# Routing most of the tokens before the last group's GLU has finished, in a fused attention, GLU and expert kernel

## The edit

`LASTC` = 2 groups (the last pair) are routed after the first block as before; the other 22 (`EARLY`) are routed inside round 12, by new steps in a list of its own (`DRAIN_STEPS`). Since the last pair isn't known then, each expert gets a region of the list with room for all 256 tokens of it (`regions`, `bases`); the list grows from 52 to 68 columns. Round 13 has its own list too (`LAST_STEPS`), with transposes, logits and norms of each group by itself. The list's 24 matmuls are divided: 12 in rounds 12 and 13, 12 in the second block. `column_i` says in which columns each unit lies, since the units in use no longer follow each other in the list. The first unit is always expert 0's, so its weights are loaded without knowing the routing: SP starts when the last attention products are done, into tiles (`raw`) that share memory with attention's A, RK, cs and masks; six of the pieces are split in round 12, the others after the list. Later units' weights come in four transfers in place of two.

```diff
...
-NSUB = NTILE * ROWS // P
+LASTC = U
+EARLY = NU - LASTC
+NREG = ((EARLY * P + NE * LASTC * P) + NE * (UNIT - 1)) // UNIT
+NSUB = NREG * UNIT // P
...
+DRAIN_STEPS = [
+ ("glu", "norm", 0), ("fin", "out", 8), ("glu", "scale", 0), ("fin", "out", 9), ("fin", "out", 10), ("glu", "turn_in", 0), ("fin", "out", 11),
+ ("fin", "square", 0), ("fin", "square", 1), ("fin", "norms", 0), ("fin", "tables", 0),
+ *gates(0, 1), ("fin", "route", 0), *gates(2, 3), ("fin", "logits", 0), ("fin", "scores", 0), *gates(4), ("fin", "scores", 1), *gates(5, 6, 7),
+ ("fin", "ranks", 0), ("fin", "slots", 0), *gates(8), *gates(9, 10, 11), ("fin", "slots", 1), ("fin", "exps", 0), ("fin", "halves", 0),
+ *[("finA", "out", x) for x in range(6)], ("fin", "hots", 0), ("fin", "shares", 0), ("fin", "list", 0), ("finA", "out", 6), ("finA", "out", 7), ("fin", "pieces", 0),
+]
+LAST_STEPS = [
+ ("fin", "square_one", 0), ("fin", "norm_one", 0), ("fin", "out", 8), ("fin", "route_one", 0), ("fin", "out", 9), ("fin", "logits_one", 0), ("fin", "out", 10), ("fin", "out", 11),
+ ("fin", "list", 1), ("fin", "square_one", 1), ("fin", "route_one", 1), ("fin", "list", 2), ("fin", "norm_one", 1), ("fin", "logits_one", 1),
+]
...
+  first_weights = [x[:, :, :].rearrange("p k f -> p (k f)") for x in (wg_hi, wg_lo, wv_hi, wv_lo)]
+  w1_hi, w1_lo, w2_hi, w2_lo = ([x[:, 0:KC * F2]] for x in first_weights)
+  raw_tiles = [sb(top, f"raw{i}", [P, KC * F2]) for i in range(2)]
+  raw = [[t[:, h * KC * F2 // 2:(h + 1) * KC * F2 // 2] for t in raw_tiles for h in range(2)]]
+  hot_quot = w2_hi[0][:, 0:NU * NSUB].rearrange("p (t c) -> p t c", t=NU)
+  hot_rem = w2_lo[0][:, 0:NU * P].rearrange("p (t c) -> p t c", t=NU)
...
+   q, second = p % W1P, p >= W1P
...
+   part, at = (2 + q // 3, q % 3) if second else (q % 2, q // 2)
+   return (raw[v][part][:, at * SIZE:(at + 1) * SIZE], hi[v][:, q * SIZE:(q + 1) * SIZE], lo[v][:, q * SIZE:(q + 1) * SIZE])
+  def load_weights(sp, e, v):
+   for h in range(2):
+    sp.dma_start(raw[v][h].rearrange("p (k f) -> p k f", k=KC),
+       w1[e, :, h * SIZE:(h + 1) * SIZE].rearrange("o (k p) f -> p (o k) f", p=P)).then_inc(w1_in[v], 16)
+   for h in range(2):
+    sp.dma_start(raw[v][2 + h].rearrange("p (f d) -> p f d", f=NF2 // 2),
+       w2[e, h * F2 // 2:(h + 1) * F2 // 2, :].rearrange("o (f p) d -> p (o f) d", p=P)).then_inc(w2_in[v], 16)
...
+     sp.wait_ge(sm["y_ready"], NU + CREDIT)
+     sp.wait_ge(sm["kv_ready"], NU + CREDIT)
+     load_weights(sp, slice(0, 1), 0)
+     sp.wait_ge(sm["shares_ready"], 1)
+     sp.dma_start(xd[0:EARLY * P, HD:XW].rearrange("(t p) o -> p t o", p=P), share).then_inc(shares_stored, 16)
...
+       elif step == "tables":
+        g.memset(ones, 1.0).then_inc(tables_ready, 1)
+        g.iota(count[:, :], [[1, P]], base=0, channel_multiplier=0, allow_small_or_imprecise_dtypes=True).then_inc(tables_ready, 1)
+        g.iota(weight8[:, :], [[-1, NE]], base=NE, channel_multiplier=0, allow_small_or_imprecise_dtypes=True).then_inc(tables_ready, 1)
+        g.iota(token[:, :], [[P, NU]], base=-NTOK, channel_multiplier=1, allow_small_or_imprecise_dtypes=True).then_inc(tables_ready, 1)
...
+       elif (step, x) == ("scores", 0):
+        dve.wait_ge(sm["lg_copied"], e + 1 + ONE)
+        dve.wait_ge(sm["norms_ready"], 1)
+        then(w.tensor_scalar(nrm[:, 0:EARLY], nrm[:, 0:EARLY], 1e-6, None, ALU.add))
+        then(w.reciprocal(rnrm, nrm[:, 0:EARLY]))
...
+        then(w.tensor_tensor(lgs, logit[:, 0:EARLY, :], over_experts(rnrm), ALU.mult))
+        then(w.tensor_scalar(lgs, lgs, rtau[:, :], None, ALU.mult))
+        then(w.tensor_reduce(mx, lgs, AX.X, ALU.max))
...
+        dve.wait_ge(tables_ready, 4)
+        then(w.tensor_tensor(eq, lgs, over_experts(mx), ALU.is_equal))
+        then(w.tensor_tensor(cand, eq, over_tokens(weight8), ALU.mult))
+        then(w.tensor_reduce(cmx, cand, AX.X, ALU.max))
+        then(w.tensor_tensor(hot, cand, over_experts(cmx), ALU.is_equal))
+        assert scored == N_HOT
+        then(w.tensor_tensor(diff, lgs, over_experts(mx), ALU.subtract))
...
+       elif (step, x) == ("slots", 0):
+        then(w.memset(keep, 1.0))
+        then(w.memset(keep[:, :, 0:1], 0.0))
+        then(w.memset(one8, 1.0))
+        dve.wait_ge(sm["ranks_ready"], 1)
+        run = lambda x: x.rearrange("p e t -> p (e t)")
+        then(w.tensor_copy(tot, totals.rearrange("p (t e) -> p e t", e=NE)))
+        then(w.tensor_tensor_scan(run(inc), run(keep), run(tot), 0.0, ALU.mult, ALU.add))
+        then(w.tensor_copy(seen[:, :], inc[:, :, EARLY - 1]))
+        then(w.tensor_scalar(regions[:, :], inc[:, :, EARLY - 1], float(1.0 / UNIT),
+        LASTC * P / UNIT + (UNIT - 1) / UNIT - (UNIT - 1) / (2 * UNIT), ALU.mult, ALU.add))
+        then(w.tensor_scalar(regions[:, :], regions[:, :], ROUND, -ROUND, ALU.add, ALU.add))
+        then(w.tensor_tensor_scan(ends, one8, regions[:, :], 0.0, ALU.mult, ALU.add))
+        then(w.tensor_tensor(bases[:, :], ends, regions[:, :], ALU.subtract))
+        then(w.tensor_scalar(bases[:, :], bases[:, :], float(UNIT), -1.0, ALU.mult, ALU.add))
...
+        then(w.tensor_tensor(inc, inc, tot, ALU.subtract))
+        then(w.tensor_tensor(rank, pR.rearrange("p (t e) -> p t e", e=NE), inc.rearrange("p e t -> p t e"), ALU.add))
+        then(w.tensor_tensor(rank, rank, over_tokens(bases), ALU.add))
+        then(w.tensor_tensor(rank, rank, hot, ALU.mult))
...
+        then(w.tensor_tensor(bases[:, :], bases[:, :], seen[:, :], ALU.add))
+        then(w.tensor_scalar(quot, slot, 1.0 / P, -(P - 1) / (2 * P), ALU.mult, ALU.add))
+        then(w.tensor_scalar(quot, quot, ROUND, -ROUND, ALU.add, ALU.add))
+        then(w.scalar_tensor_tensor(out=rem, in0=quot, scalar=-float(P), in1=slot, op0=ALU.mult, op1=ALU.add))
+       elif step == "hots":
+        dve.wait_ge(sm["gv_ready"], NP * NF)
+        for t in range(EARLY):
+        w.tensor_scalar(hot_rem[:, t, :], count[:, :], rem[:, t:t + 1], None, ALU.is_equal).then_inc(hots_ready, 1)
+        w.tensor_scalar(hot_quot[:, t, :], count[:, 0:NSUB], quot[:, t:t + 1], token[:, t:t + 1],
+        ALU.is_equal, ALU.mult).then_inc(hots_ready, 1)
...
+        dve.wait_ge(sm["exps_ready"], 1)
+        then(w.tensor_reduce(esum, ex, AX.X, ALU.add))
+        then(w.tensor_scalar(esum, esum, 1e-9, None, ALU.add))
+        w.reciprocal(share, esum[:, :, None].to_broadcast([P, EARLY, XW - HD])).then_inc(sm["shares_ready"], 1)
...
+        for p in range(W1P):
+        dve.wait_ge(w_hi_ready, p + 1)
+        whole, hi, lo = piece(p, 0)
+        w.tensor_tensor(lo, whole, hi.bitcast(F32), ALU.subtract).then_inc(w_lo_ready, 1)
...
+       elif step == "norms":
+        s.activation(nrm[:, 0:EARLY], ssq2[:, 0:EARLY], ACT.Sqrt).then_inc(sm["norms_ready"], 1)
+       elif step == "exps":
+        act.wait_ge(sm["score_step"], N_DIFF)
+        s.activation(ex, diff, ACT.Exp).then_inc(sm["exps_ready"], 1)
...
+        for p in range(W1P):
+        if p == 0:
+        act.wait_ge(w1_in[0], 32)
+        whole, hi, _ = piece(p, 0)
+        s.activation(hi, whole, ACT.Copy).then_inc(w_hi_ready, 1)
...
+        act.wait_ge(sm["x2_ready"], e * U + s_ + 1 + ONE)
+        s.activation(unused, x2[s_][:, :], ACT.Square, accum_out=ssq2[:, e * U + s_:e * U + s_ + 1]).then_inc(sm["ssq2_ready"], 1)
...
+        s.activation(nrm[:, t:t + 1], ssq2[:, t:t + 1], ACT.Sqrt).then_inc(nrm_ready, 1)
...
+        s_ = x
+        pe.wait_ge(sm["to_copied"], e * U)
+        pe.wait_ge(sm["x2_ready"], e * U + s_ + 1 + ONE)
+        for kk in range(KC):
...
+        ins.then_inc(sm["to_ready"], 1)
...
+        pe.wait_ge(sm["state_ready"], NU + ONE)
+        pe.wait_ge(sm["to_copied"], e * U + s_ + 1)
...
+        ins = mm.matmul(pG[1][at, s_ * NE:(s_ + 1) * NE], x2T[:, kk, s_ * P + j * BLOCK:s_ * P + (j + 1) * BLOCK],
...
+        pe.wait_ge(sm["x_ready"], NU + ONE)
+        pe.wait_ge(sm["score_step"], N_HOT)
+        picked = flat(im_t[1], EARLY * NE)
+        mm.matmul(pR, upto[:, :], picked, start=True, stop=True)
+        mm.matmul(totals, ones, picked, start=True, stop=True).then_inc(sm["ranks_ready"], 1)
+       elif step == "list":
+        pe.wait_ge(sm["state_ready"], NU + ONE)
+        for t in range(x * LISTED, (x + 1) * LISTED):
+        pe.wait_ge(hots_ready, 2 * (t + 1))
+        mm.matmul(listed, hot_rem[:, t, :], hot_quot[:, t, :], start=(t == 0), stop=False)
...
+     g.memset(zrow[:, :], 0.0).then_inc(sm["r_const"], 1)
...
      pool.dma_start(xd[NTOK:NTOK + 1, :], zrow[:, :]).then_inc(sm["zero_stored"], 16)
-     pool.wait_ge(sm["r_step"], n_quot_hot)
-     g.tensor_tensor(hot_quot[:, :, :], hot_quot[:, :, :].bitcast(F32), token[:, :, None].to_broadcast([P, NU, NSUB]),
-        ALU.mult).then_inc(sm["quot_ready"], 1)
+     for u in range(U):
+      pool.wait_ge(x2_stored[u], NP * 16)
...
+     pool.wait_ge(shares_stored, 16)
      pool.wait_ge(sm["gate_stored"], 16)
      pool.wait_ge(sm["r_step"], n_listed)
...
+     def columns(n):
```

(84 more changed lines are left out.)

265 lines of the change are left out of this document (132 added, 133 removed).

## What the kernel has to compute

```
...
S_re, S_im = (new_re + kv, new_im)                       # a decayed state per head
y[:, :, t] = einsum('bhd,bhde->bhe', q[:, :, t], S_re)
...
xn = x / rms * rms_g
return (silu(xn @ w_gate) * (xn @ w_val)) @ w_out         # 384 -> 1536 -> 384
...
logits = xn @ en.T / tau                                  # cosine with 8 expert names
expert_idx = argmax(logits, axis=1)
for e in range(E):
    mask = expert_idx == e
    h = maximum(x[mask] @ w1[e], 0)                       # 384 -> 1024
    out[mask] = gate_w[mask, None] * (h @ w2[e])          # 1024 -> 384
```

## The kernel as it stood

| | |
|---|---|
| median of the runs | 1264.04 us |
| the profiled execution's own time | 1262.22 us |
| its span | 1260.5 us |
| PE, DVE, ACT, POOL busy | 93%, 64%, 49%, 28% of the span |
| mean granted clock of TensorE | 0.98 |

### Profiler output for the unedited kernel

One profiled execution on the slowest core, in us unless ns is written; L12 is line 12 of the kernel. 1 busy time (PEld: TensorE's weight loads), 2 busy tenths in 40 slices (PEclk: granted clock), 3 DMA queues, 4 the chain that ended last, 5 costly groups with the idle time before them and its releaser, 6 DMA issues. The chain is left out here.

```text
span 1260.5 us, 46228 instructions
## 1 busy us (share of the span) xinstructions
PE 1168.7 (93%) x20003; PEld 1022.5 (81%) x20003; DVE 803.5 (64%) x1551; ACT 619.5 (49%) x1322; POOL 354.3 (28%) x345
## 2 busy tenths in 40 slices
PE   1777899999999999999999999999978999999996
PEld 0456879798887969797887979797958999999996
DVE  5886968676777767677777777363136555545553
ACT  4756464564647464655636474534213344433442
POOL 7141342332406061333315060300003222222222
PEclk9879999999999999999999999999988999999998
DMA  6222321210303030210203020000007633333411
GB/s 163 65 64 40 102 49 31 47 34 5 77 3 78 4 65 15 46 35 22 59 3 78 3 52 4 22 9 9 8 15 249 215 103 101 139 138 132 135 38 31
DMA packets 153380, 78.35 MB, mean 62 GB/s; under 512 B 130715, under 2 KB 144571, under 8 KB 153200
## 3 DMA queue, kind: packets, MB, share of 16 engines
q1 hardware_dynamic: 144800, 59.04, 17.7%
q0 software_dynamic: 4384, 11.88, 3.2%
q10 hardware_dynamic: 4016, 4.73, 1.2%
HBM read 66.15 MB, written 11.06 MB: 61 GB/s over the span
## 5 line engine op out<-in xcount | busy, mean ns | idle before, releaser
L969 PE MATMUL pO<-wo_sb,hid 128*128 128x384 f32 x576 | 204.4, 493 | 1.9 <-issue 1.3
L773 ACT ACTIVATE silu<-pGV 128x256 f32<-128x256 f32 x144 | 55.2, 384 | 218.9 <-PE pGV L955 218.4
L969 PEld LDWEIGHTS pO<-wo_sb,hid 128*128 128x128 f32 x576 | 102.5, 190 | 58.1 <-issue 1.7
L953 PE MATMUL pGV<-xT_hi,wg_hi 128*128 128x256 f32 x432 | 134.0, 310 | 0.6 <-DVE hid L621 0.4
L1278 ACT ACTIVATE h_hi<-pH 128x256 fp32r<-128x256 f32 x128 | 49.2, 384 | 166.4 <-PE pH L1223 166.4
L621 DVE TENSOR_TENSOR hid<-silu,pGV 128x256 f32<-128x256 f32 x144 | 59.4, 414 | 107.8 <-ACT silu L773 107.5
L423 POOL TENSOR_TENSOR qcs<-qin,kin 128x384 f32<-128x384 f32 x24 | 24.5, 1022 | 355.8 <-issue 336.6
L955 PE MATMUL pGV<-xT_hi,wg_lo 128*128 128x256 f32 x432 | 121.8, 282 | 0.0
L954 PE MATMUL pGV<-xT_lo,wg_hi 128*128 128x256 f32 x432 | 121.4, 281 | 0.4 <-issue 0.4
L954 PE MATMUL pGV<-xT_lo,wv_hi 128*128 128x256 f32 x432 | 121.4, 281 | 0.0
L953 PE MATMUL pGV<-xT_hi,wv_hi 128*128 128x256 f32 x432 | 121.3, 281 | 0.0
...
## 6 DMA issues: line engine op xcount, KB each, us to landing
...
```

The costliest lines, as they stand in the source:

```text
L953: mm.matmul(to, hi, x_hi[:, kk, :], start=(kk == 0), stop=False)
L969: ins = mm.matmul(pO[:, 0:HD], hid[:, f, s_ * P:(s_ + 1) * P], wo_sb[:, f, :], start=(f == 0), stop=(f == NF - 1))
```

## Expected

PE's nearly idle 36.75 us between output products and experts was taken as the bound. T at 931.7 plus 16.8 gave 948.5, 17.7 us less; minus 0.7 for the clock, 17.0 less: median 1247.0 us, range 1241 to 1254.

## On the chip

New time over old: 0.985, so faster.

| | before | after |
|---|---|---|
| median, us | 1262.05 (1259.9 to 1264.88, 4 runs) | 1243.16 (1241.6 to 1244.92, 4 runs) |
| ratio | | 0.985, 95% interval 0.9827 to 0.9873 |
| profiled execution, us | 1262.22, span 1260.5 | 1244.92, span 1242.9 |
| T, end of the last output product | 929.42 | 930.83 |
| first expert matmul | 966.17 | 948.44 |

The kernel became 18.9 us faster by the medians, and the forecast was 1247.0. In the two traces the first expert matmul comes 17.73 us earlier and the span is 17.6 us shorter.

A forecast was written before the change was run, and what follows sets the result against it.

The forecast's parts named there:

- chain with three ends close together: Before the experts: first gather, DVE's weight split and `busy` end within 1.6 us; gaining more needs all three earlier.
- rival D: Expert units: one more unit is run, two tiles or 35.3 us more, 1282.3 us; chance 0.02.
- rival E: First tile or tiles: another cause holds the first tile or slows the tiles, about 1264 us; chance 0.04.
- Before T: PE ahead of the last output product's end: added counts, list matmuls, transposes and logits cost 2.3 us, T at 931.7.
- DVE's new steps in the gate phase: Round 12's gates: 32 waiting DVE instructions, about 9.6 us, hidden in DVE's waits and costed at nothing.
- One-hots: DVE in the output products: 0.52 us a pair, 22 pairs 11.4 us; at the other end 0.64 a pair, 14.1 us.
- The reserve: DVE before the last logits: work takes 20.3 us, needed at 21.0, so hidden with 0.7 us over.
- Rival C: DVE in round 12 too slow, by one-hots or waiting steps: 2 to 5 us, say 1250.5 us; chance 0.14.
- From T to the first expert matmul: Last pair's routing, list and gather: 16.8 us, first expert matmul at 948.5 in place of 966.17.
- The clock: Behind T: 0.7 us taken off the gain, as the clock falls to half and `busy` may end 1.2 after the gather.
- rival B: Start of the experts: clock still half, loses 2.5 us and `busy` ends 1.2 late, 1250.0 us; chance 0.13.
- The transfers beside the path: Beside the last routing: gates' store a twelfth of before, zero row's store 1.8 us, landing at some 8.5, before the list.

The follow-up runs named there:

- e5: The kernel before the change with `busy(12)` in place of `busy(18)` in block 2; 1263.54 us, ratio 0.9989 to the kernel before.
- e3: The changed kernel with all routing of the 22 groups moved behind the last pair's logits, same instructions; 1265.44 us, ratio 1.0011 to the kernel before.
- e2: The changed kernel with all 12 pieces of the first expert's weights split after the list, as before the change; 1246.71 us.
- e9: The changed kernel with the six low parts of the first expert's weights subtracted twice in the output products; 1247.17 us.
- e6: The changed kernel with the 22 groups' 44 one-hot instructions issued twice in the output products; 1254.65 us, ratio 0.991 to the kernel before.
- e8: The changed kernel with three small edits behind the output products, plus unneeded PE products behind the last group's transposes and the last logits; 1244.33 us.
- e10: The changed kernel with three small edits behind the output products, plus two sets of unneeded PE products only before block 2's last listings; 1243.47 us.
- e1: The changed kernel without its five `busy` matmuls (`busy(5)` taken out); 1248.43 us, ratio 0.9867 to the kernel before.

## Afterwards

### Why the prediction was right, by its steps

- **What bounds.** The chain with three ends close together was right: e5 shows `busy` alone worth 1.2 us, e3 shows nothing gained while the list is late, e2 shows the split worth about 1. The tiles took 282.46 us, 282.35 before, so neither rival D nor rival E came.
- **Before T.** 2.3 us were forecast, 1.41 measured between the two traces (1.27 from A). The counts' 0.6 was about right: 0.61 between the two starts of the products, 0.47 from A. The first list step cost 0 instead of 0.3. The rest, forecast 1.4 (transposes 0.9, logits 0.3, changes 0.2), was 0.80: the transposes hold PE 0.32 us from start to the next product (925.95 to 926.27), since the 0.9 took two rows' durations, whose ends overlap with what follows.
- **DVE's new steps in the gate phase cost nothing.** Right: from 885 to 912.5 PE is busy 27.48 of 27.50 us, and from A to the first output product it is 26.97 us where it was 26.50, the counts included. The recorded 9.6 us for the new steps is 9.1 by its own terms; in e3, where they stand alone, they take 10.0 with 0.8 of waiting for the counts. DVE still waited here (from 885 to 930, against the earlier trace rows):

```profile
DVE hid L721 <- ACT silu L938: 17.2, 10, 4.2
```

- **One-hots.** 0.52 a pair forecast, 0.43 measured as pitch (917.70 - 917.27): 9.3 us for 22, not 11.4. Each instruction has a length of 0.28 or 0.31, more for the pair than forecast, but the next starts 0.20 to 0.23 later, as nothing waits between them. That overlap was no part of the forecast, which added up lengths. The 0.625 us of the earlier trace rows for a scalar from memory is not the price of the instruction alone: 176 columns of that kind take 0.31 here with POOL idle (`897.49 0.31 DVE L729 TENSOR_SCALAR re<-re,rtau`). That POOL beside it made it slow is likely; no run separates this. The sentence on the Trainium skill ("VectorE: DVE Perf Modes", "Mode 2×_2P") gave the right direction, but the reason it gives is hardly to be seen: a two-source instruction on 176 columns took 0.34, one with a scalar from memory 0.31, and no run here shows two results a cycle. The reserve became 2.09 instead of 0.7, which e9 confirms: DVE was done 17.9 us after the products' start and not 20.3, and was needed at 20.0 and not 21.0.
- **Rival C, the slow DVE,** didn't come. At its 0.64 a pair, counted from 917.27, the fourth pair would be done at 919.8, still ahead of the first list step, and all 22 would end 4.8 us later than they did, 2.7 us more than the reserve: it would have been paid at the logits, as the prediction has it. A delay ahead of all the one-hots is another case; it is paid 12 us earlier, at the first list step, with the clock's loss on top, as e6 shows. That deadline the prediction doesn't name.
- **From T to the first expert matmul.** 16.8 forecast with 0.7 for the clock behind it, 17.61 measured. By terms, forecast and measured: DVE's start 3.3 and 3.12; ten DVE steps and PE's counts 3.3 and 3.73 (the counts 1.6 and not 1.2, the clock being at 0.50); six steps and four one-hots 2.3 and 2.16; list and copy 0.5 and 0.76 (the same clock); POOL's start 0.6 and 1.02; the gather 4.6 and 4.3; transposes to the first matmul 2.2 and 2.52. Each is within 0.45, and they cancel in part. The first expert matmul was forecast at 948.5 and came at 948.44. That close a hit is luck: T came 0.9 us sooner than forecast, and the chain behind it took 0.8 us longer.
- **The clock.** The 0.7 us were set for `busy` that ends late or a slow first tile. That didn't happen:

```profile
934.00:943.00 9.00, 7.29 (x23) 5.66 (x24) 6.47 (x37) 3.09 (x5) 2.38 (x5) 0.50 0.02 1
...
944.00:946.00 2.00, 1.47 (x5) 0.57 (x3) 1.90 (x3) 0.00 (x0) 1.39 (x3) 1.00 0.44 127
```

  The granted clock is 0.50 (1.2 GHz) from 934 to 943, though PE is busy 7.29 of those 9 us, and 1.00 from 944 on, before the first row is turned. What it cost was in the short matmuls on the chain: 0.5 us by e8 and e10. The rule cited of the Trainium skill ("TensorE: Matmul & The Clock Gate", "HAM oscillation — how this bites in real kernels"), that the burst after a wait starts cold, agrees with e6, where the clock was 0.50 in the products behind PE's wait of 5.93 us, and with e1, where it was 0.50 in the first expert matmuls and the loss 2.2 us; rival B was that case, and `busy(5)` is what keeps the kernel out of it.
- **The transfers beside the path.** The gates' store, a twelfth in size, took 1.5 us (4.0 KB), the zero row's 1.8 as before; neither was late.

```profile
routed_rows<-gate SPq DMA_DIRECT2D x1, 4.0 KB, 1.5
```

- **The time.** 17.0 us forecast, 17.6 to 17.7 in the traces; as the two errors around T cancel, what is left is the 0.7 set aside for the clock and not needed. The distance between 1247.0 and 1243.16, 3.8 us, is 0.6 to 0.7 in the mechanism, 2.0 in the base (the kernel before had a median of 1264.04 in the runs that the forecast started from, and 1262.05 beside the changed one), and the rest is that these medians lie 18.9 apart, 1.2 more than the traces, within what the first 880 us vary.
